# A new order of the two-tile steps in a sparse attention, and one threshold for two tiles

## What was changed

VectorE: the two maxima of a step now stand together, and one instruction makes both thresholds, from a view of two columns that are two elements apart (`nmax` and `thr` are widened for that). The reciprocals of the row sums (`inverse`) move within the steps, and wait only for the sums and no longer for the fill values. ScalarE: the exponentials of a step's two tiles stand closer together, with evacuations and rounding between the steps; q and k of a pair's first head are rounded one right after the other. TensorE: transposes and value products are spread differently between the scores. The amount of work is otherwise unchanged.

```diff
-            nmax, thr = sb1("nmax", [P, 2]), sb1("thr", [P, 2])
+            nmax, thr = sb1("nmax", [P, 2, 2]), sb1("thr", [P, 2, 2])
...
                 score(m, 3)
                 values(m - 2, 1)
+                values(m - 2, 2)
                 transpose(m - 1, 1)
                 score(m, 4)
+                transpose(m - 1, 2)
                 score(m, 5)
-                values(m - 2, 2)
-                transpose(m - 1, 2)
+                values(m - 2, 3)
+                transpose(m - 1, 3)
+                transpose(m - 1, 4)
                 score(m, 6)
-                transpose(m - 1, 3)
+                transpose(m - 1, 5)
                 score(m, 7)
-                values(m - 2, 3)
-                transpose(m - 1, 4)
-                transpose(m - 1, 5)
+                values(m - 2, 4)
+                transpose(m - 1, 6)
+                transpose(m - 1, 7)
                 score(m, 8)
-                transpose(m - 1, 6)
+                transpose(m - 1, 8)
                 score(m + 1, 0)
-                values(m - 2, 4)
-                transpose(m - 1, 7)
-                transpose(m - 1, 8)
+                values(m - 1, 0)
+                transpose(m - 1, 9)
+                transpose(m - 1, 10)
                 score(m + 1, 1)
...
                 exp_tile(m, 0)
-                split_hi(m + 1, 0, 0)
                 exp_tile(m, 1)
                 evacuate(m - 2, 10)
+                split_hi(m + 1, 0, 0)
                 split_hi(m + 1, 1, 0)
+                evacuate(m - 1, 0)
                 exp_tile(m, 2)
-                evacuate(m - 1, 0)
                 exp_tile(m, 3)
                 evacuate(m - 1, 1)
+                split_hi(m + 1, 0, 1)
+                evacuate(m - 1, 2)
                 exp_tile(m, 4)
-                split_hi(m + 1, 0, 1)
                 exp_tile(m, 5)
...
-            def threshold(p, t):
+            def thresholds(p, t):
...
-                dve.wait_ge(s_max, n + 1)
-                dve.tensor_scalar(thr[:, n % 2:n % 2 + 1], nmax[:, n % 2:n % 2 + 1], -1.0, tau_sb[:],
-                                  ALU.mult, ALU.subtract).then_inc(s_thr, 1)
+                dve.wait_ge(s_max, n + 2)
+                dve.tensor_scalar(thr[:, :, 0], nmax[:, :, 0], -1.0, tau_sb[:], ALU.mult, ALU.subtract).then_inc(s_thr, 1)
...
-                dve.wait_ge(s_thr, n + 1)
+                dve.wait_ge(s_thr, n // 2 + 1)
...
-                dve.wait_ge(s_den, 4 * p + 2 * late + 2)
+                dve.wait_ge(s_den, 4 * p + 2 * late + 1)
...
-            def two_tiles(p, t, of=None, late=0):
+            def two_tiles(p, t, first=None, then=None, last=None):
...
                 row_max(*a)
-                threshold(*a)
-                if of is not None and late:
-                    inverse(of, late)
+                if first is not None:
+                    inverse(*first)
                 row_max(*b)
-                threshold(*b)
-                if of is not None and not late:
-                    inverse(of, late)
+                thresholds(*a)
+                if then is not None:
+                    inverse(*then)
                 mask(*a)
                 mask(*b)
+                if last is not None:
+                    inverse(*last)
...
-                two_tiles(m, 0, m - 1, 1)
+                two_tiles(m, 0, first=(m - 1, 1))
                 two_tiles(m, 2)
-                two_tiles(m, 4, m, 0)
+                two_tiles(m, 4, last=(m, 0))
                 two_tiles(m, 6)
-                two_tiles(m, 8)
-                two_tiles(m + 1, 1, m, 1)
+                two_tiles(m, 8, last=(m, 1))
+                two_tiles(m + 1, 1)
                 two_tiles(m + 1, 3)
-                two_tiles(m + 1, 5, m + 1, 0)
+                two_tiles(m + 1, 5, then=(m + 1, 0))
                 two_tiles(m + 1, 7)
```

More of the change, by code:

```diff
@@ L285, in two_pairs @@
                 values(m - 2, 1)
+                values(m - 2, 2)
                 transpose(m - 1, 1)
                 score(m, 4)
+                transpose(m - 1, 2)
                 score(m, 5)
-                values(m - 2, 2)
-                transpose(m - 1, 2)
+                values(m - 2, 3)
+                transpose(m - 1, 3)
+                transpose(m - 1, 4)
                 score(m, 6)
-                transpose(m - 1, 3)
+                transpose(m - 1, 5)
                 score(m, 7)
-                values(m - 2, 3)
-                transpose(m - 1, 4)
-                transpose(m - 1, 5)
+                values(m - 2, 4)
+                transpose(m - 1, 6)
+                transpose(m - 1, 7)
                 score(m, 8)
-                transpose(m - 1, 6)
+                transpose(m - 1, 8)
                 score(m + 1, 0)
-                values(m - 2, 4)
-                transpose(m - 1, 7)
-                transpose(m - 1, 8)
+                values(m - 1, 0)
+                transpose(m - 1, 9)
+                transpose(m - 1, 10)
                 score(m + 1, 1)
-                transpose(m - 1, 9)
+                transpose(m, 0)
                 score(m + 1, 2)
-                values(m - 1, 0)
-                transpose(m - 1, 10)
+                values(m - 1, 1)
+                transpose(m, 1)
                 score(m + 1, 3)
-                transpose(m, 0)
+                transpose(m, 2)
                 score(m + 1, 4)
-                values(m - 1, 1)
+                values(m - 1, 2)
+                transpose(m, 3)
                 score(m + 1, 5)
-                transpose(m, 1)
+                transpose(m, 4)
                 score(m + 1, 6)
[L315 to L319, removed]
+                values(m - 1, 3)
                 transpose(m, 5)
                 transpose(m, 6)
+                score(m + 1, 7)
+                transpose(m, 7)
                 score(m + 1, 8)
-                values(m - 1, 3)
                 values(m - 1, 4)
-                transpose(m, 7)
                 transpose(m, 8)
@@ L494, in exp_tile @@
                 act.activation(e_sb[n % 2][:].rearrange("p (a s) -> p a s", a=2), S[n % 2][:, :, 0:HALF],
-                               ACT.Exp, bias=nmax[:, n % 2:n % 2 + 1]).then_inc(s_exp, 1)
+                               ACT.Exp, bias=nmax[:, n % 2, 0:1]).then_inc(s_exp, 1)
             def split_hi(p, w, h):
@@ L547, in two_pairs @@
                 exp_tile(m, 0)
-                split_hi(m + 1, 0, 0)
                 exp_tile(m, 1)
                 evacuate(m - 2, 10)
+                split_hi(m + 1, 0, 0)
                 split_hi(m + 1, 1, 0)
+                evacuate(m - 1, 0)
                 exp_tile(m, 2)
-                evacuate(m - 1, 0)
                 exp_tile(m, 3)
                 evacuate(m - 1, 1)
+                split_hi(m + 1, 0, 1)
+                evacuate(m - 1, 2)
                 exp_tile(m, 4)
-                split_hi(m + 1, 0, 1)
                 exp_tile(m, 5)
-                evacuate(m - 1, 2)
+                evacuate(m - 1, 3)
+                evacuate(m - 1, 4)
                 split_hi(m + 1, 1, 1)
+                evacuate(m - 1, 5)
                 exp_tile(m, 6)
-                evacuate(m - 1, 3)
                 exp_tile(m, 7)
-                evacuate(m - 1, 4)
-                evacuate(m - 1, 5)
+                evacuate(m - 1, 6)
+                x_out(m - 2)
+                evacuate(m - 1, 7)
+                evacuate(m - 1, 8)
                 exp_tile(m, 8)
-                evacuate(m - 1, 6)
                 exp_tile(m + 1, 0)
-                x_out(m - 2)
+                evacuate(m - 1, 9)
+                evacuate(m - 1, 10)
                 split_hi(m + 2, 0, 0)
@@ L572, in two_pairs @@
                     x_hi_of(0)
-                evacuate(m - 1, 7)
-                evacuate(m - 1, 8)
+                evacuate(m, 0)
                 exp_tile(m + 1, 1)
+                exp_tile(m + 1, 2)
+                evacuate(m, 1)
                 split_hi(m + 2, 1, 0)
[L577 to L580, removed]
                 if m == PAIRS - 2:
@@ L583, in two_pairs @@
                     weight_hi(1)
-                evacuate(m, 0)
+                evacuate(m, 2)
+                exp_tile(m + 1, 3)
                 exp_tile(m + 1, 4)
+                evacuate(m, 3)
                 split_hi(m + 2, 0, 1)
-                evacuate(m, 1)
-                exp_tile(m + 1, 5)
+                split_hi(m + 2, 1, 1)
                 if m == PAIRS - 2:
@@ L591, in two_pairs @@
                     weight_hi(3)
-                split_hi(m + 2, 1, 1)
-                evacuate(m, 2)
+                evacuate(m, 4)
+                exp_tile(m + 1, 5)
                 exp_tile(m + 1, 6)
-                evacuate(m, 3)
-                evacuate(m, 4)
                 evacuate(m, 5)
+                evacuate(m, 6)
+                evacuate(m, 7)
                 exp_tile(m + 1, 7)
-                evacuate(m, 6)
                 exp_tile(m + 1, 8)
                 x_out(m - 1)
-                evacuate(m, 7)
```

(6 more changed lines are left out.)

## The computation

```python
# q, k, v: (4, 8, 576, 64) float32, tau = 0.02
scores = scale * np.matmul(q, k.transpose(0, 1, 3, 2))
thresh = np.max(scores, axis=-1, keepdims=True) - tau
scores = np.where(scores >= thresh, scores, -1000000000.0)
scores = scores - np.max(scores, axis=-1, keepdims=True)
attn = np.exp(scores)
attn = attn / (np.sum(attn, axis=-1, keepdims=True) + 1e-09)
x = np.matmul(attn, v)            # then (2304, 512)
h = x @ w_in                      # (512, 2048)
x = (h * np.tanh(softplus(h))) @ w_out
out = (x @ w_a * (x @ w_b)) @ w_out2   # 1536 wide
```

## Where the time went without the edit

| | before |
|---|---|
| time, median of 3 (us) | 1205.92 (1205.09 to 1206.09) |
| profiled execution: time, span (us) | 1205.89, 1203.7 |
| busy in the span: PE, DVE, ACT, POOL | 95%, 58%, 46%, 25% |
| chain of waits by engine: PE, DVE, issue, ACT | 78%, 10%, 5%, 4% |
| TensorE clock granted, mean | 0.99 |

### Profiler output for the unedited kernel

One profiled execution on the slowest core, in us unless ns is written; L12 is line 12 of the kernel. 1 busy time (PEld: TensorE's weight loads), 2 busy tenths in 40 slices (PEclk: granted clock), 3 DMA queues, 4 the chain that ended last, 5 costly groups with the idle time before them and its releaser, 6 DMA issues.

```text
span 1203.7 us, 18509 instructions
## 1 busy us (share of the span) xinstructions
PE 1142.0 (95%) x6648; PEld 1032.0 (86%) x6648; DVE 703.3 (58%) x1471; ACT 556.2 (46%) x1083; POOL 300.3 (25%) x346
## 2 busy tenths in 40 slices
PE   4799999998989999999999998999999999999998
PEld 3666666666679999999999998999999999999997
DVE  5788887888769787888787897322121121211211
ACT  3677877778755544545444555422122121221211
POOL 4788887788500000000000033730000000000000
PEclk9799999999999999999999999999999999999999
DMA  5324324241322100000000011420000000000000
GB/s 139 80 61 91 87 66 102 63 90 58 110 77 69 37 2 1 0 0 0 0 0 0 1 53 53 123 54 27 1 1 26 0 26 0 0 26 0 27 1 27
DMA packets 32044, 47.45 MB, mean 39 GB/s; under 512 B 5872, under 2 KB 15088, under 8 KB 31984
## 3 DMA queue, kind: packets, MB, share of 16 engines
q1 hardware_dynamic: 31504, 46.09, 14.8%
q10 hardware_dynamic: 480, 0.59, 0.2%
HBM read 41.94 MB, written 4.72 MB: 39 GB/s over the span
## 4 chain that ended last, share of the span: by engine, by line
PE 78%; DVE 10%; issue 5%; ACT 4%; POOL 1%; DMA 1%; SPq 1%; DVEq 0%; ACTq 0%; POOLq 0%
PE YB L334 5%; PE HB L334 5%; PE HB L335 5%; PE HB L336 5%; PE YB L336 5%; PE YB L335 5%; PE AB L334 4%; PE OB L402 4%; PE AB L335 4%; PE AB L336 4%; PE BB L336 4%; PE OB L401 4%; PE BB L335 4%; PE BB L334 4%; PE OB L400 4%
## 5 line engine op out<-in xcount | busy, mean ns | idle before, releaser
L884 DVE TENSOR_TENSOR bc<-AB,bc 128x384 f32<-128x384 f32 x72 | 40.1, 558 | 264.4 <-ACT bc L692 264.4
L913 POOL TENSOR_TENSOR W<-stage,W 128x512 fp32r<-128x512 f32 x39 | 54.6, 1414 | 424.7 <-ACT W L482 424.6
L692 ACT ACTIVATE bc<-BB 128x384 f32<-128x384 f32 x72 | 35.3, 490 | 262.5 <-PE BB L336 259.6
L334 PE MATMUL YB<-g_hi,W 128*128 128x384 f32 x384 | 130.1, 339 | 8.2 <-DVE g_lo L804 6.0
L494 ACT ACTIVATE e_sb<-S,nmax 128x576 f32<-128x576 f32 x144 | 106.9, 743 | 55.7 <-DVE nmax L726 55.6
L726 DVE TENSOR_REDUCE nmax<-S 128x1 f32<-128x576 f32 x144 | 108.6, 754 | 40.3 <-PE S L232 25.0
L336 PE MATMUL YB<-g_hi,W 128*128 128x384 f32 x384 | 129.9, 338 | 0.0
L334 PE MATMUL HB<-x_hi,W 128*128 128x384 f32 x384 | 129.8, 338 | 0.0
L335 PE MATMUL YB<-g_lo,W 128*128 128x384 f32 x384 | 129.6, 338 | 0.0
L335 PE MATMUL HB<-x_lo,W 128*128 128x384 f32 x384 | 129.5, 337 | 0.0
L336 PE MATMUL HB<-x_hi,W 128*128 128x384 f32 x384 | 129.3, 337 | 0.0
(11 more groups left out here) (86 smaller groups left out, 2674.1 us busy)
## 6 DMA issues: line engine op xcount, KB each, us to landing
stage<-w SPq DMA_DIRECT2D x68, 256.0 KB, 2.7
qk_raw<-qkT SPq DMA_DIRECT2D x32, 288.0 KB, 4.3
v_sb<-v SPq DMA_DIRECT2D x16, 320.0 KB, 3.1
out<-xT SPq DMA_DIRECT2D x18, 256.0 KB, 2.6
qk_raw<-qkT SPq DMA_DIRECT2D x30, 144.0 KB, 3.9
qk_raw<-qkT SPq DMA_DIRECT2D x30, 128.0 KB, 4.1
qk_raw<-qkT SPq DMA_DIRECT2D x30, 16.0 KB, 3.8
qk_raw<-qkT ACTq DMA_DIRECT2D x2, 144.0 KB, 5.5
```

What stands on the lines that cost most here:

```text
L334: pe.matmul(o, w_hi, m_hi, start=first, stop=False)
L913: pool.tensor_tensor(w_slot(at, 1), stage[stage_of[q]][:], w_slot(at, 0).bitcast(f32), ALU.subtract).then_inc(s_wlo, 1)
```

## Timing with the edit

The edit hardly moved the run time (+0.21%).

The changed kernel takes 1209.31 us (1206.75 to 1210.97), the kernel before 1206.44 us in the same series: a ratio of 1.0021, 95% interval 1.0011 to 1.0030. It is slower by 0.2%, where 1195 us was forecast.

A forecast was written before the change was run, and what follows sets the result against it. TensorE and VectorE were taken to share the limit in the attention. VectorE would lose 13 us of work, but TensorE's idle share capped the gain at 22 us; half, about 11 us, gave 1195 us, range 1185 to 1206.

The forecast's parts named there:

- TensorE and VectorE bound the attention together: In the attention: TensorE busy 41.62 of 45 us, VectorE repeating two-tile steps, tied by two score buffers; 72 steps, about 299 us.
- the new order would shorten the waits for scores: Attention: transposes and value products spread over the steps should shorten VectorE's waits for scores, 16.6 us in 225 us.
- half of TensorE's idle share, 11 us: Attention: the gain forecast for the whole change, about 11 us, taken as half the cap set by TensorE's idle time.
- a cap: Attention: TensorE's own work stays, so its idle share, 3.38 of 45 us or 7.5%, limits the gain to 22 us.
- a slot of 0.18 us, 13 us in all: VectorE in the attention: one threshold fewer per step, between maxima and masks, removes 72 x 0.18 = 13 us of work.
- The other side: Attention: masks waiting 0.68 us more for exponentials every second step, 24 us, would outweigh the gain: 1219 us; chance of slower 0.13.

## Looking back

### Why the prediction failed

The main cause of the slower time is the two-column threshold. In the kernel before with this alone, the time rose from 1206.3 to 1229.9 us (ratio 1.0196). In the changed kernel with two one-column thresholds in its place, it fell to 1194.0 us (ratio 0.9890). The new order of the work is a gain of about 12 us (1193.5 us alone, ratio 0.9902), and the threshold takes back some 15 us.

- *That TensorE and VectorE bound the attention together, that the new order would shorten the waits for scores, and that half of TensorE's idle share, 11 us, would come back.* The order alone gave about 12 us, but that the size fits is luck. The 11 us were a chosen half of a cap, for order and merge together, and between 70 and 295 us, at a granted clock of 1.00, TensorE's idle time fell with the order alone only from 18.2 to 14.5 us, by a fifth. VectorE's waits for scores did shorten there, from 24.8 to 16.9 us, but its reciprocals then waited 9.8 us for GpSimd's sums, which they had not done before. What shrank in a step is the stretch from its first mask to its second, from 0.92 to 0.74 us, 72 x 0.18 = 13 us: the masks' waits for the exponential fell from 8.1 to 0.5 us. The prediction had this wait only as a risk. Which part of the new order took it away was not run by itself.
- *That the merge takes a slot of 0.18 us, 13 us in all, off VectorE's path.* This step failed, and its sign with it. Three things were wrong in it. First, the slot that went stood between the two maxima and not, as the prediction had it, between the maxima and the masks; there the second maximum waits for its score in any case: with the one-column thresholds moved behind both maxima, that stretch shortened by 0.05 us, the next grew by 0.06, and the time stayed (1194.0 against 1193.5 us). Second, a mask needed only its own tile's threshold before, and now it waits for the whole instruction, which itself waits for the second maximum: 0.13 us a step, seen with GpSimd's split work nearly gone. Third, the new form waits for GpSimd. The prediction let the threshold that is left keep the old length, 0.21 us; it took 0.48 us on the mean (34.6 us over 72) and up to 1.33 us, and 18 of the 34.6 us are waiting.
- *What the wait for GpSimd is.* Two-column thresholds that begin during GpSimd's subtraction for k end 0.02 us after it; 15 of 72 do, at 1.16 us, against 0.23 us with GpSimd idle. One-column thresholds during the same subtraction took 0.21 us. With GpSimd's split work cut to 8 of 576 columns, the two-column kernel fell from 1209.3 to 1192.5 us, the one-column kernel only from 1194.0 to 1186.1: the gap between the forms went from 15 to 6 us. So about 9 us of it hang on the wait for that work, if the cut helps both forms alike in all else. The two columns lie two elements apart; two columns side by side were not run.
- *What the Trainium skill says to it.* The Trainium skill's page "SBUF — State Buffer", section "SBUF: two separate sides", has VectorE and GpSimd share one pair of SBUF ports as an exclusive lock, taken for a whole instruction, by VectorE only in a mode with two ports or, against a GpSimd instruction that reads SBUF, with two SBUF inputs; the ends of the thresholds here agree to 0.02 us. The Trainium skill's page "VectorE: DVE Perf Modes", section "What auto-detection actually checks", gives that mode to an operation with one source, both sides in SBUF, when the outermost counts other than one are both even or equal. The two-column form meets that and waited, and the one-column form has no such count and did not. No trace shows the mode itself.
- *The other side.* The way to a slower time that was named, masks that wait more for the exponential, did not occur. Between 70 and 295 us the changed kernel shows no such wait.
- *Where the time stands in the trace.* In the profiled executions the changed kernel's masks are 5.1 us behind by tile 24, at 70.9 us, and 5.4 us by the last, at 318.9 us; in between the gain of the order and the cost of the threshold nearly cancel. TensorE's granted clock between 25 and 70 us was 0.73 of full speed, against 0.81 before, but the other runs speak against the clock as the main cause: with GpSimd's subtraction cut in halves, the changed kernel was 4.0 us behind at the same tile at 0.96, and the kernel before with the two-column threshold alone 7.7 us behind at 1.00. Of the 5.4 us, 2.7 us remain in the span. The kernel before ran at half clock, 1.2 GHz, for two stretches of 3.4 us behind the attention (granted 0.51 from 346.9 us and 0.50 from 742.9 us), the changed one at 1.00 from 342 to 1200 us. Half of 2 x 3.4 us, 3.4 us, is an estimate of the most that this cost the kernel before, enough for the 2.7 us that went.

### What to carry to other kernels

Before two small instructions are merged, ask which of them the next consumer waited for, and what the merged one must wait for: here the price of a slot was read correctly and its place was not. An instruction that changes its shape, even from one column to two, is a new instruction, whose duration the old row does not give; look at what the neighbouring engine runs beside it. A change in several parts is worth timing part by part: the order alone was 12 us faster, the merge alone 24 us slower, and the whole 3 us slower, so the parts do not simply add up.

### What the runs showed of the hardware

A threshold on 128x2 elements waited up to 1.33 us for a GpSimd instruction that it shares no data with, and thresholds on 128x1, two in its place, never did (0.21 us in all 144 of the kernel before). Each of the 54 two-column ones that began while GpSimd was busy ended 0.02 us or more after the instruction that was running. Cutting the GpSimd instruction in two let the threshold in between only at times: 7 of 14 that began in the first half ended 0.03 us after it, and 7, as the one at 213.49 us with 1.16 us, only after the second. In the profile this waiting stands as busy time of VectorE, with no wait and no releaser; its sign is the spread of one shape's durations (0.23 to 1.33 us). The masks, with one operand in PSUM and one in SBUF, took 0.81 to 0.82 us in all 144 cases of the changed kernel, 125 of them while GpSimd was busy.
